# A narrower score mask, other warming products, new orders in the front, and all in-block weight residuals on GpSimd

**Profiler page.** The page is one execution under the profiler, slowest core; times in us unless marked ns, Lnnn a source line. Parts: engine busy times, 40 slices in busy tenths (PEclk is TensorE's granted clock), DMA queues, the critical chain, the costliest instruction groups (busy, mean ns, idle before and its releaser), DMA issues.

```text
span 1022.1 us, 19300 instructions
## 1 busy us (share of the span) xinstructions
PE 996.1 (97%) x7213; PEld 947.7 (93%) x7213; DVE 538.1 (53%) x965; ACT 405.3 (40%) x953; POOL 97.0 (9%) x112
## 2 busy tenths in 40 slices
PE   7898999999999999999999999999999999999998
PEld 6888899998999998999999999999999999999997
DVE  6688786775876758757556545233243142242211
ACT  5556544544444444444455443232232232132111
POOL 3523310000200002000012221000000000000000
PEclk9699999999999999999999999999999999999999
DMA  8921320103201023110064400100100100100000
GB/s 159 277 72 29 86 54 20 49 13 90 71 19 48 13 55 96 27 51 7 14 186 149 146 1 1 62 1 1 62 0 0 62 0 2 60 0 16 16 1 31
DMA packets 98800, 52.19 MB, mean 51 GB/s; under 512 B 60564, under 2 KB 92840, under 8 KB 98728
## 3 DMA queue, kind: packets, MB, share of 16 engines
q1 hardware_dynamic: 93992, 50.00, 17.6%
q10 hardware_dynamic: 4736, 1.18, 0.8%
HBM read 41.72 MB, written 9.44 MB: 50 GB/s over the span
## 4 chain that ended last, share of the span: by engine, by line
PE 86%; DVE 7%; issue 2%; ACT 2%; DMA 1%; ACTq 0%; DVEq 0%
PE banks L1222 29%; PE banks L1151 17%; PE banks L1137 16%; PE banks L1237 15%; PE banks L1118 2%; PE banks L1102 2%; PE banks L1091 2%; PE banks L1080 1%; DVE pos L935 1%; DMA k_tok_first<-in_k_dram 1%; DVE sm L890 1%; PE banks L1123 1%; PE banks L1106 1%; DVE sm L902 1%; PE banks L1094 1%
## 5 line engine op out<-in xcount | busy, mean ns | idle before, releaser
L1222 PE MATMUL banks<-xnhi,W_front 128*128 128x384 f32 x672 | 176.0, 335 | 0.0
L976 DVE TENSOR_TENSOR g<-banks,silu 128x384 f32<-128x384 f32 x72 | 40.1, 556 | 236.6 <-ACT silu L748 236.6
L1151 PE MATMUL banks<-g1hi,W_front 128*128 128x288 f32 x640 | 146.3, 305 | 0.0
L1137 PE MATMUL banks<-xhi,W_front 128*128 128x288 f32 x640 | 145.3, 304 | 0.0
L748 ACT ACTIVATE silu<-banks 128x384 f32<-128x384 f32 x72 | 35.4, 492 | 259.8 <-PE banks L1222 259.8
L1222 PEld LDWEIGHTS banks<-xnhi,W_front 128*128 128x128 f32 x672 | 121.8, 188 | 1.3
L935 DVE SCALAR_TENSOR_TENSOR pos<-neg,coef,pos 128x288 f32<-128x288 f32 x128 | 72.1, 564 | 78.6 <-ACT neg L711 78.5
L1222 PE MATMUL banks<-xnlo,W_front 128*128 128x384 f32 x336 | 112.5, 335 | 0.0
L1151 PEld LDWEIGHTS banks<-g1hi,W_front 128*128 128x128 f32 x640 | 107.8, 190 | 3.6 <-issue 3.6
L1137 PEld LDWEIGHTS banks<-xhi,W_front 128*128 128x128 f32 x640 | 109.0, 192 | 1.2 <-issue 1.2
L710 ACT ACTIVATE pos<-banks 128x288 f32<-128x288 f32 x128 | 52.1, 407 | 129.9 <-PE banks L1137 129.6
(11 more groups left out here) (152 smaller groups left out, 1909.9 us busy)
## 6 DMA issues: line engine op xcount, KB each, us to landing
W_raw<-in_moe_w_out_dram SPq DMA_DIRECT2D x26, 256.0 KB, 4.8
x_scratch<-xbuf SPq DMA_DIRECT2D x8, 576.0 KB, 3.4
xn<-x_scratch SPq DMA_DIRECT2D x6, 768.0 KB, 4.6
out_dram<-ysb SPq DMA_DIRECT2D x18, 256.0 KB, 2.2
vwin<-in_v_dram SPq DMA_DIRECT2D x90, 51.0 KB
W_raw<-in_moe_w_in_dram SPq DMA_DIRECT2D x16, 256.0 KB, 5.7
q_tok<-in_q_dram SPq DMA_DIRECT2D x56, 72.0 KB, 2.1
v<-in_v_dram SPq DMA_DIRECT2D x26, 144.0 KB
```

Of the source, the lines that this page charges most:

```text
L976: dve.tensor_tensor(g2[:, c % 2, :], val_b[c % 2][:, 0:TB2], silu[:, c % 2, :], ALU.mult).then_inc(s_g2, 1)
L1137: last = pe.matmul(hb[c % 2][:, 0:TB1], w, x[:, t, :], start=(t + j == 0), stop=(t == KT - 1 and j == 2))
L1151: last = pe.matmul(acc[t][:, 0:TB1], w, g[:, c % 3, :], start=(c == 0 and j == 0), stop=(c == C1 - 1 and j == 2))
L1222: last = pe.matmul(bank[:, 0:TB2], w, x[:, t, :], start=(t + j == 0), stop=(t == KT - 1 and j == 2))
```

**Old kernel.**

| | us |
|---|---|
| median of 3 runs (1020.04 to 1020.5) | 1020.4 |
| the profiled execution, its own time | 1023.92 |
| its span, from the first to the last instruction | 1022.1 |
| PE busy in the span | 996.1 (97%) |
| DVE busy | 538.1 (53%) |
| ACT busy | 405.3 (40%) |
| POOL busy | 97.0 (9%) |

**Task.**

```python
# attention, for q, k, v of shape (4 batches, 8 heads, 576 positions, 64)
q_d, k_d, v_d = means over groups of 4 positions            # 144 positions each
out_d   = softmax(q_d k_d^T / 8) v_d, repeated 4 times      # coarse attention
out_loc = softmax(q k^T / 8 where |i - j| < 4 else -1e9) v  # local attention
x = (out_d + out_loc) as (2304 tokens, 512)
# first MLP, 2048 hidden units
h = x @ w_in;  g = max(h, 0) + alpha * min(h, 0);  x2 = g @ w_leaky
# second MLP, 1536 hidden units
xn = x2 / sqrt(mean(x2^2) + 1e-6) * rms_g
out = (silu(xn @ w_gate) * (xn @ w_val)) @ w_out
```

**Modification.** The mask covers only the local scores. DVE takes the maxima of the coarse scores straight from PSUM, then adds the mask to the 612 local columns; in the first group ACT's exponential reads the coarse scores from PSUM, and releases the banks; in later groups a third DVE operation subtracts the maxima while it copies the coarse scores out, and releases them. The queries get two places and are loaded two pairs ahead. One head of the first keys is loaded by SP. The three orders of the front are new, with 42 warming products in place of 44. In block 0 all low parts of pieces are POOL's.

```diff
-    LO_DVE = [n for n in HI_ORDER if n % 2 == 0]
-    LO_POOL = list(EARLY_POOL) + [n for n in HI_ORDER if n % 2 == 1]
+    LO_DVE = list(EARLY) + [n for n in LATE if n % 2 == 0]
+    LO_POOL = list(EARLY_POOL) + [n for n in HI_ORDER if n not in LO_DVE]
...
-    FIRST_PE = "W12 A0 W2 A1 W2 B0 W2 A2 W3 B1 A3 W4 B2 K0 W3 C0 W2 B3 W3 D0 W4 C1 W3 C2 W2 D1 W2 C3 D2 D3"
-    FIRST_ACT = "A0 A1 A2 P0 A3 E0 P1 E1 C0 K0 P2 E2 P3 E3 C1 H0 D0 C2 X0 D1 C3 H2 D2 X1 D3 X2 X3 H4"
-    FIRST_DVE = "A0 A1 B0 A2 B1 A3 F0 B2 B3 F1 F2 F3 D0 L0 X0 D1 D2 X1 D3 X2 X3 L2 L4"
+    FIRST_PE = "W8 A0 W2 A1 W2 B0 W2 A2 W3 B1 A3 W6 B2 K0 W1 C0 W1 B3 W4 D0 W8 C1 W3 C2 D1 W1 C3 D2 D3"
+    FIRST_ACT = "A0 A1 A2 P0 E0 A3 P1 E1 C0 H0 P2 E2 D0 P3 E3 C1 X0 K0 C2 D1 C3 D2 X1 D3 X2 X3 H2 H4"
+    FIRST_DVE = "A0 A1 B0 A2 B1 F0 A3 B2 B3 F1 D0 F2 F3 X0 D1 L0 D2 X1 D3 X2 X3 L2 L4"
...
-        mask = sb("mask", [QW, 2, SCORES], f32, part1)
-        q_tok = sb("q_tok", [PR, 3, 2, D], f32, part1)
+        mask = sb("mask", [QW, 2, LOCAL], f32, part1)
+        q_tok = sb("q_tok", [PR, 2, 3, 2, D], f32, part1)
...
 # SP, loads of queries and of the first keys
-                if not first:
-                    sp.wait_ge(s_filled["A"], step_count(b, h, "A", p, 0) - (1 if h or p == 0 else FILLS[0]))
+                if not first and not (isinstance(b, int) and b == 0 and p < 2):
+                    filled(sp, *((b, h, "A", p - 2) if p >= 2 else (b, 0, "A", p + 2) if h else (b - 1, 1, "A", p + 2)))
...
-                    if p + 1 < G:
-                        load_q(b, h, p + 1)
+                    if p + 2 < G:
+                        load_q(b, h, p + 2)
...
-            for p in range(G):
+            load_q(0, 0, 0)
+            load_k(sp, 0, 0, heads=(1,))
+            for p in range(1, G):
                 load_q(0, 0, p)
...
             load_q(0, 1, 0)
+            load_q(0, 1, 1)
             for n in (4, 6, 8, 10, 1, 3):
                 load_piece(n)
...
 # ACT, first group
                 if kind == "P":
                     act.wait_ge(s_dmax, p + 1)
                     for e in range(2):
-                        last = act.activation(sm[:, e, LOCAL:SCORES], sm[:, e, LOCAL:SCORES], ACT.Exp,
+                        last = act.activation(sm[:, e, LOCAL:SCORES],
+                                              bank_pair(0, 0, "B", p)[0:QW, e, LOCAL:SCORES], ACT.Exp,
...
-                    last.then_inc(s_expd, 1)
+                    last.then_inc(s_drained["B"], 1)
...
 # ACT, later groups
                 if kind == "P":
-                    act.wait_ge(s_dmax, n + 1)
+                    drained(act, b, h, "B", p)
...
-            load_k(act, 0, 0)
+            load_k(act, 0, 0, heads=(0,))
...
 # DVE, first group
-                    dve.tensor_tensor(sm[:, :, 0:SCORES], bank_pair(0, 0, kind, p)[0:QW, :, 0:SCORES],
-                                      mask[:, 0, :].unsqueeze(1).to_broadcast([QW, 2, SCORES]), ALU.add
-                                      ).then_inc(s_drained["B"], 1)
-                    drained(dve, 0, 0, kind, p)
-                    dve.tensor_reduce(negmax[:, buf, :, WH:WH + 1], down, axis=AX.X, op=ALU.max, negate=True
-                                      ).then_inc(s_dmax0, 1)
+                    scores = bank_pair(0, 0, kind, p)[0:QW, :, :]
+                    dve.tensor_reduce(negmax[:, buf, :, WH:WH + 1], scores[:, :, LOCAL:SCORES], axis=AX.X, op=ALU.max,
+                                      negate=True).then_inc(s_dmax0, 1)
+                    dve.tensor_tensor(sm[:, :, 0:LOCAL], scores[:, :, 0:LOCAL],
+                                      mask[:, 0, :].unsqueeze(1).to_broadcast([QW, 2, LOCAL]), ALU.add
+                                      ).then_inc(s_masked, 1)
+                    dve.wait_ge(s_dmax0, p + 1)
+                    dve.wait_ge(s_masked, p + 1)
+                    dve.tensor_scalar(negmaxd[:, buf, :], negmax[:, buf, :, WH], 1.0 / FACTOR ** 2, None, ALU.mult
+                                      ).then_inc(s_dmax, 1)
                     dve.tensor_reduce(negmax[:, buf, :, 0:WH], local, axis=AX.X, op=ALU.max, negate=True
                                       ).then_inc(s_max, 1)
...
 # DVE, later groups
-                    dve.tensor_tensor(sm[:, :, 0:SCORES], bank_pair(b, h, kind, p)[0:QW, :, 0:SCORES],
-                                      mask[:, h, :].unsqueeze(1).to_broadcast([QW, 2, SCORES]), ALU.add
+                    scores = bank_pair(b, h, kind, p)[0:QW, :, :]
+                    dve.tensor_reduce(negmax[:, buf, :, WH:WH + 1], scores[:, :, LOCAL:SCORES], axis=AX.X, op=ALU.max,
+                                      negate=True).then_inc(s_dmax0, 1)
+                    dve.tensor_tensor(sm[:, :, 0:LOCAL], scores[:, :, 0:LOCAL],
+                                      mask[:, h, :].unsqueeze(1).to_broadcast([QW, 2, LOCAL]), ALU.add
+                                      ).then_inc(s_masked, 1)
+                    dve.wait_ge(s_dmax0, n + 1)
+                    dve.tensor_tensor(down, scores[:, :, LOCAL:SCORES],
+                                      negmax[:, buf, :, WH:WH + 1].to_broadcast([QW, 2, SD]), ALU.add
                                       ).then_inc(s_drained["B"], 1)
-                    drained(dve, b, h, kind, p)
-                    dve.tensor_reduce(negmax[:, buf, :, WH:WH + 1], down, axis=AX.X, op=ALU.max, negate=True
-                                      ).then_inc(s_dmax0, 1)
...
 # DVE, block 0
-                    if pieces:
-                        for n in SPLIT_IN_CHUNK[c]:
-                            if n % 2 == 0:
-                                piece_lo(n)
```

More of the change, by code:

```diff
@@ L205, in attention_into_two_mlps_kernel @@
         s_wlo = [sem("s_wlo_dve"), sem("s_wlo_pool")]
-        s_q_in = sem("s_q_in")
+        s_q_in = [sem(f"s_q_in{i}") for i in range(2)]
         s_k_in = sem("s_k_in")
@@ L217, in attention_into_two_mlps_kernel @@
         s_qd = sem("s_qd")
+        s_masked = sem("s_masked")
         s_dmax0 = sem("s_dmax0")
@@ L266, in wait_lo @@
         def wait_lo(eng, n):
-            by_pool = n in EARLY_POOL or n % 2 == 1
+            by_pool = n in LO_POOL
             eng.wait_ge(s_wlo[by_pool], (LO_POOL if by_pool else LO_DVE).index(n) + 1)
@@ L372, in drained, with load_k @@
             eng.wait_ge(s_drained[kind], step_count(b, h, kind, p, j))
-        def load_k(eng, b, p):
+        def load_k(eng, b, p, heads=(0, 1)):
             n0 = H * b + 2 * p
@@ L382, in load_k @@
                 eng.wait_ge(s_filled["A"], step_count(b, 0, "A", p - 1, 2) if p else sum(FILLS) * G * (b - 1) + FILLS[0] * G)
-            for e in range(2):
+            for e in heads:
                 eng.dma_start(dst[:, :, e, :], kf[bass.ds(n0 + e, 1), :, :]
@@ L424, in load_q @@
                 first = is_first(b, h)
-                dst, sem_in = (q_tok_first[:, p], s_q_first[p]) if first else (q_tok[:, :], s_q_in)
-                if not first:
-                    sp.wait_ge(s_filled["A"], step_count(b, h, "A", p, 0) - (1 if h or p == 0 else FILLS[0]))
+                dst, sem_in = (q_tok_first[:, p], s_q_first[p]) if first else (q_tok[:, p % 2], s_q_in[p % 2])
+                if not first and not (isinstance(b, int) and b == 0 and p < 2):
+                    filled(sp, *((b, h, "A", p - 2) if p >= 2 else (b, 0, "A", p + 2) if h else (b - 1, 1, "A", p + 2)))
                 for e in range(2):
@@ L481, in after_step @@
                 if kind == "A" and j == 0:
-                    if p + 1 < G:
-                        load_q(b, h, p + 1)
+                    if p + 2 < G:
+                        load_q(b, h, p + 2)
                     elif h == 0:
-                        load_q(b, 1, 0)
+                        load_q(b, 1, p + 2 - G)
                     elif more:
-                        load_q(b + 1, 0, 0)
+                        load_q(b + 1, 0, p + 2 - G)
                 if kind == "A" and j == 2 and p + 1 < G:
@@ L889, in attention @@
                     filled(dve, b, h, kind, p)
-                    dve.tensor_tensor(sm[:, :, 0:SCORES], bank_pair(b, h, kind, p)[0:QW, :, 0:SCORES],
-                                      mask[:, h, :].unsqueeze(1).to_broadcast([QW, 2, SCORES]), ALU.add
+                    scores = bank_pair(b, h, kind, p)[0:QW, :, :]
[7 more added lines that the diff above has]
+                                      negmax[:, buf, :, WH:WH + 1].to_broadcast([QW, 2, SD]), ALU.add
                                       ).then_inc(s_drained["B"], 1)
-                    drained(dve, b, h, kind, p)
-                    dve.tensor_reduce(negmax[:, buf, :, WH:WH + 1], down, axis=AX.X, op=ALU.max, negate=True
-                                      ).then_inc(s_dmax0, 1)
+                    dve.wait_ge(s_masked, n + 1)
                     dve.tensor_reduce(negmax[:, buf, :, 0:WH], local, axis=AX.X, op=ALU.max, negate=True
                                       ).then_inc(s_max0, 1)
-                    dve.wait_ge(s_dmax0, n + 1)
```

(13 more changed lines are left out.)

5 lines of the change are left out of this document (1 added, 4 removed).

**Effect.** Faster: a run takes 0.55% less time than it did.

| | before | after |
|---|---|---|
| median, 7 runs each (us) | 1020.12 | 1014.4 |
| lowest to highest | 1018.5 to 1021.06 | 1012.39 to 1017.7 |
| the profiled execution, own time / span | 1023.92 / 1022.1 | 1013.07 / 1011.3 |

The ratio is 0.9945, 95% interval [0.9928, 0.9963], so the change is faster, by 5.7 us. That is inside the range of 1003.5 to 1016.5, and about half of the 11.0 that I had forecast. The two profiled executions differ by 10.85 us, which is nearly the forecast sum. So there are two questions: what the profiles hold that the medians don't, and whether the sum came out for the forecast reasons.

The account below looks back on a forecast made before the run. PE was taken as nearly always busy, with gains only before 116 us from idle time, half clock and C's waits for DVE. Terms -7.2 - 2.4 - 1.7 + 1.3 - 2.8 + 1.8 = -11.0 gave 1009.4 us, range 1003.5 to 1016.5.

Parts of the forecast that it names:

- term 2: Clock: up of chunks 0 and 1 at full clock, -2.4 us; half-speed stretch from 64 us gone, -1.7.
- term 1: Front: new orders and shorter B start block 0 at 34.3 us in place of 41.49; -7.2 us.
- the wait's 1.7 us: Block 0: the half-speed stretch from 64 to 67.5 us goes if the idle time before it shrinks; -1.7 us.
- Term 3: Chunks 0 and 1: GpSimd's pieces hold five DVE operations, 0 to 1.3 us each; +1.3 us.
- Term 4: Block 0: DVE loses ten low parts to POOL, so PE's waits of 5.8 us become 3.0; -2.8 us.
- Term 5: Later blocks: DVE releases B's banks 0.5 us later with no piece removed; +1.8 us.
- Part 6: Second place for queries, priced at nothing: no PE wait in the trace was for a query load.
- the forecast's own range: Likeliest case, 1009.4 us with its own range 1006 to 1012; chance 0.50.
- the two rivals of 1013.4 and 1014.9: Clock still falls in the front (1013.4 us, chance 0.24); block 0 gains nothing (1014.9 us, chance 0.06).
- block 0 gains nothing: Rival for block 0: POOL's second piece holds each F; -5.5 us in all, 1014.9 us, chance 0.06.
- The slower case: Rival: C waits for the later bank release in 18 later pairs; +1.6 us in all, 1022.0 us, chance 0.08.

Follow-up runs that it names:

- e9: Kernel before with more warming products where PE stood idle in the front (12 for 3, 10 for 4, 5 for 3), nothing else; 1020.5 us, ratio 0.9992.
- a1: The changed kernel measured once more, unedited, with the clock of each execution; 1013.64 us, ratio 0.9937 to the kernel before.
- e1: The kernel before run again unchanged, to see the granted clock of several executions; 1020.38 us, ratio 0.9997.
- e10: Changed kernel with one place for queries again, group 1's second load back behind the weight pieces; 1017.47 us, ratio 0.9968 to the kernel before.
- e11: Changed kernel with C one slot later for the second half of each sequence, query turns too; 1015.09 us, ratio 0.9946 to the kernel before.
- e12: Changed kernel with both edits: GpSimd starting its weight pieces later, and C one slot later; 1016.64 us, ratio 0.9964 to the kernel before.
- e2: Changed kernel with DVE making the low parts of even pieces again in block 0; 1018.51 us, ratio 0.999 to the kernel before.
- e3: Changed kernel with the old B (mask over 900 columns, release by DVE's first operation) in all groups but the first; 1015.37 us, ratio 0.9957 to before.
- e5: Changed kernel with GpSimd starting its weight pieces only after DVE's own three, 1 and 3 between 6, 8, 10; 1013.89 us, ratio 0.9938 to before.
- e8: Kernel before with one part of the change alone, all in-block low parts of block 0 on GpSimd; 1018.31 us, ratio 0.998.

**Why the prediction was right or wrong.**

**The sum (-11.0): near the profiles by luck, twice too large for the medians.** The stages can be compared one by one, since block 0 and block 1 each begin with a turn of queries. Block 1 begins at 115.71 and 106.00 us in the first profiles of before and after, at 111.54 in e9's and at 106.65 in a1's; block 0 at 41.49, 34.58, 37.73 and 36.06; the spans are 1022.1, 1011.3, 1017.6 and 1011.7. That gives

| change in us | forecast | first profiles | from e9 to a1 |
|---|---|---|---|
| front | -7.2 | -6.9 | -1.7 |
| block 0 | -5.6 | -2.8 | -3.2 |
| behind it | +1.8 | -1.1 | -1.0 |
| sum | -11.0 | -10.8 | -5.9 |

The first two columns agree in the sum only since block 0 gave 2.8 us less than I had and the later blocks 2.9 us more. The last column sets two executions of nearly full clock against each other (0.998 and 1.000; e9 is the old kernel with more warming products, and its median is that of before). It is near the medians' 5.7 to 7, and 2.5 us of its block 0 are e9's wait for queries.

The step that failed for the medians is the last one, "the median of runs is 3.5 us below the profiled time, and 1020.4 - 11.0": it takes off from a usual execution what was priced in one of the slowest quarter (e1). The mean clocks, 0.989 in the profile and 0.995 in the usual execution, differ by up to 6 us of the span (an estimate, 0.006 of 1022), so these 3.5 us can well be time at 1.2 GHz themselves, which term 2, the half clock inside term 1 and the wait's 1.7 us were to win back. Without them 11.0 would have been about 7.5 (an estimate), near the 5.7 to 7 measured (medians; the ratios 0.9945 and 0.9937 give 5.6 and 6.4). That is nearness too, not proof, since two other terms were wrong.

**Term 1, the front: place right, worth wrong.** Block 0 began at 34.58 (forecast 34.3) and 36.06. But of the 7.2 us, 3.8 were the half clock: e9 has the old steps at full clock and begins block 0 at 37.73. The release of the banks by P on ACT, which I charged nothing for, made PE wait for 0.68 and 0.50 us (before B1 and B2); DVE's other steps covered it, as I had assumed (the normalisations ended at 30.17, forecast 30.6). And what is left wouldn't have been kept without the second place for queries (e10).

**Term 2, the clock: right in direction.** The front of the changed kernel is at 2.4 GHz in its two profiles, and its executions are mostly at 0.997 or more; 1.2 GHz still comes behind C's wait of 1.78 us in one of them. The front isn't safe from it: with the same three orders the profiles of e11 and e12 have 1.2 GHz from 29 us on until block 0 has begun, and those of e2 and e3 from 19 to 23.

**Term 3, GpSimd in the way in chunks 0 and 1: right** in the profile: 1.02 us for piece 2 and about 0.7 inside `up` of chunk 0, where +1.3 stood. But e5 takes it away and gains nothing, so it wasn't on what ends block 0.

**Term 4, block 0: wrong in size.** C's waits in block 0 went from 5.3 to 3.6 in one profile and to 5.0 in the other (a1), where I had 3.0. I had set F's end between nothing held and 1 us held; it was held by 0.8 us every time, and the later release, which I had, took another half. The upper end of my own interval for pair 1 (1.5) was the value. Still the move is worth 2 us alone (e8) and 4 in the changed kernel (e2); in e2 some 2 to 3 us of it go with the clock, which I had only as 1.7 us beside it.

**Term 5, later blocks: wrong sign.** The later release does cost (0.68 and 0.71 us at two places that had 0.14 and 0.25), but I had put it at nothing that DVE's five operations of a B are together about 0.3 us shorter. With them gone are the three waits of key turns (0.54, 0.60 and 0.77 us), e3 brings these back, and it is 1 to 2 us slower, not faster. I had priced only DVE's releases there; these waits of PE were DVE's too, through ACT's copy (e3). How much of each comes from the shorter B, and how much from which of DVE's operations GpSimd then holds, isn't separated.

**Part 6, the second place for queries: wrong.** "They start over 9 us before use" was true of the trace I had (issued at 42.23, used at 51.78), and only since its front was late. There the load waited for PE; SP's queue was free for it 0.9 us earlier, and no more (e9). I even wrote that without cover it is 4 us, and didn't ask whether the change itself takes the cover away. It does: PE wants these queries 6.6 to 7.4 us earlier (45.16 and 44.39 us), the queue doesn't get to the load sooner, and in e10 it took 6.9 us from its issue to PE's start, with a wait of 4.23. This error cost no time in the forecast, since the change brings the second place with it; it is the reason that was missing.

**The rivals.** 1014.4 and 1013.64 lie outside the forecast's own range of 1006 to 1012, and near the two rivals of 1013.4 and 1014.9. Neither is what happened as a whole: the front kept its clock in both profiles, though not in every execution of this front (e11, e12), and block 0 gained by moving the low parts (e2). But half of "block 0 gains nothing" is there: GpSimd's second piece did hold each F. The slower case didn't come: DVE's three operations release the banks 1.51 us after B's start (53.87 to 55.38), where I had 1.57.

**What to carry to other kernels.**

Before pricing a stretch at a low clock, look whether the profiled execution is a usual one: its time against the median of runs is the test, and here the gap of 3.5 us was the warning. Check a forecast stage by stage, since a sum can agree while two of its stages are wrong by 3 us each. When a change moves a stage forward, list every load behind it whose start is set by another queue, and ask for each what its new slack is; a cover is only as good as the stage that gave it. A wait that sits at one instruction because an engine is behind comes back at the next one when the instruction is moved (e5, e11).

**What the runs showed of the hardware.**

Two engines took turns at SBUF, and each waited for whole instructions of the other. DVE's product of 0.79 us ended 0.65 us after the end of the GpSimd operation that was running when it began (mean of the four 1585 ns). It goes the other way too: GpSimd's low part at 70.08 us took 2.22 in place of 1.28, while DVE ran two operations with two SBUF inputs from 69.94 to 71.14. DVE's operations with one operand in PSUM kept their time beside GpSimd's (0.44 for L905, 0.78 for the mask over 612 columns at 256.95). The Trainium skill (GPSIMD Engine Reference, 1. Specifications) names just these conditions, and the trace agrees. One kind of GpSimd operation didn't hold DVE: beside an `affine_select` of the mask, L847 took 0.51 at 30.03 us, where it took 0.98 beside the sums of v.

The Trainium skill also has reads of PSUM dearer for VectorE (VectorE: DVE Perf Modes, errata table). Here the maximum over 288 columns took 0.45 us from SBUF and 0.44 from PSUM (L899 at 53.87), so no such price was seen.

The clock fell behind some idle stretches and not behind others of the same length, even at the same place of the same kernel. These are C's third wait in block 0 in the two profiles of before, the first without a fall and the second with 1.2 GHz from 91.7 to 99 us:
```profile
92.15 0.46 PE L1102 MATMUL banks<-ident,sm 96*102 96x96 f32 x3 [2.52 <-DVE sm L890]
91.68 0.72 PE L1102 MATMUL banks<-ident,sm 96*102 96x96 f32 x3 [2.53 <-DVE sm L890]
```
Likewise it fell behind 1.78 us in the profile after and not behind 1.79 in a1. What decides it stays open. The clock goes with a good part of the spread between executions of one kernel (medians from 1018.7 to 1022.9 us by the clock in e1's table), but not with all of it: at 0.993 to 0.995 alone before took 1017.68 to 1022.86.
